# Second layer, five of six token blocks: down products of two periods as Strassen's seven, weights' sums in lighter periods

### What does this kernel compute?

```python
# q, k, v, alpha: (4, 8, 768, 48)
for t in range(S):
    state = alpha[:, :, t, :, None] * state + einsum('bhd,bhe->bhde', k[:, :, t], v[:, :, t])
    y[:, :, t] = einsum('bhd,bhde->bhe', q[:, :, t], state)
x = y.transpose(0, 2, 1, 3).reshape(3072, 384)
h = x @ w_in                        # (384, 2048)
x = (h / (1 + exp(-1.702 * h))) @ w_out     # (2048, 384), layer one
h = x @ w_in2
out = (h - tanh(h)) @ w_out2        # layer two
```

### Which lines change?

In the first five blocks of layer two the down products of two periods, for output channel blocks 0 and 1, are one 2 x 2 block product: weights (two hidden slices x two channel blocks of 128) by g (two hidden slices x two halves of 256 tokens). It is made as seven products (Strassen's in Winograd's form) of 128 x 128 by 256 columns, each still three fp32r matmuls; channel block 2 keeps its six matmuls of 512 columns. The seven sums stay in PSUM over the block (`PW`). VectorE makes four sums of g in each pair of periods and their low part, ScalarE their high part; the weights' sums are made once, from the last block of layer one on. At a block's end VectorE combines the seven sums in seven additions, after one copy by ScalarE. GH, GL and G get a second buffer, and the pair is issued two up products later.

```diff
+def paired(T):
+
+    return L1B <= T < L1B + L2B - 1
+
+
 def products_order():
 
     order, pending = [], []
     for N in range((L1B + L2B) * NF):
         order.append(("up", N))
-        late = {128: 4, 256: 3}.get(width(N // NF), 1)
-        while len(pending) >= late:
-            order.append(("down", pending.pop(0)))
-        pending.append(N)
-    return order + [("down", N) for N in pending]
+        T, f = divmod(N, NF)
+        if paired(T):
+            if N % 2:
+                order += pending
+                pending = [("pair", N - 1)]
+        else:
+            late = {128: 4, 256: 3}.get(width(T), 1)
+            if T == L1B + L2B - 1 and f < 4:
+                late = 2
+            if pending and pending[0][0] == "pair":
+                order += pending
+                pending = []
+            while len(pending) >= late:
+                order.append(pending.pop(0))
+            pending.append(("down", N))
+    return order + pending
 
 
 PRODUCTS = products_order()
...
+def place(N):
+
+    if N >= L1B * NF:
+        return N // 2 % 2, slice(N % 2 * TB, (N % 2 + 1) * TB)
     w = width(N // NF)
     n = N % NF % (2 * TB // w)
-    return slice(n * w, (n + 1) * w)
+    return 0, slice(n * w, (n + 1) * w)
+
...
+        PW = [pX[0][:, 2, :], pX[0][:, 3, :], pZ[0][:, 0, :], pZ[0][:, 1, :], pZ[0][:, 2, :], pZ[0][:, 3, :], pX[1][:, 2, :]]
...
+        def at(buffers, N):
+            b, c = place(N)
+            return buffers[b][:, c]
+
+        def pair_of(N):
+
+            return (N - L1N) // 2
...
             def w_low2(side, F):
                 pool.wait_ge(whi2_done[side], F + 1)
+                if side:
+                    pool.wait_ge(s_step, 4 * (F // 2 + 1))
                 nc.gpsimd.tensor_tensor(slice_of(side, 1, F), w_raw(side, F), slice_of(side, 0, F).bitcast(F32), ALU.subtract
...
+            def down_pair(N):
+
+                T, f = divmod(N, NF)
+                k, n = f // 2, pair_of(N)
+                pe.wait_ge(gl_done, N + 2 - L1P)
+                pe.wait_ge(tlo_done, n + 1)
+                if T == L1B:
+                    pe.wait_ge(wlo2_done[1], f + 2)
+                    pe.wait_ge(slo_done, k + 1)
+                if k == 0:
+                    pe.wait_ge(o_copied, KC * T)
+
+                def w(F, m):
+                    return [wout(part, F, m) for part in U2]
+
+                def s_of(i):
+                    return [x[:, k, i, :] for x in (Shi, Slo)]
+
+                def g(M, h):
+                    return [at(x, M)[:, h * TB // 2:(h + 1) * TB // 2] for x in (GHs, GLs)]
+
+                def t_of(i):
+                    return [x[n % 2][:, i, :] for x in (Thi, Tlo)]
+
+                sevenths = ((w(f, 0), g(N, 0)), (w(f + 1, 0), g(N + 1, 0)), (s_of(3), g(N + 1, 1)), (w(f + 1, 1), t_of(3)),
+                            (s_of(0), t_of(0)), (s_of(1), t_of(1)), (s_of(2), t_of(2)))
+                for i, (wt, x) in enumerate(sevenths):
+                    for a, b in ((0, 0), (1, 0), (0, 1)):
+                        nc.tensor.matmul(PW[i], wt[a], x[b], start=(k == 0 and i % 2 == 0 and a + b == 0),
+                                         stop=(k == NF // 2 - 1 and b == 1), skip_group_check=True)
+                for F in (f, f + 1):
+                    wt, x = w(F, 2), [at(x, N + F - f) for x in (GHs, GLs)]
+                    for a, b in ((0, 0), (1, 0), (0, 1)):
+                        last = nc.tensor.matmul(pO[2], wt[a], x[b], start=(F == 0 and a + b == 0),
+                                                stop=(F == NF - 1 and b == 1))
+                last.then_inc(o_done, 2)
...
-                    nc.scalar.activation(GH[:, columns(N)], g_raw(N), ACT.Copy).then_inc(gh_done, 1)
+                    nc.scalar.activation(at(GHs, N), g_raw(N), ACT.Copy).then_inc(gh_done, 1)
+                if paired(T) and f % 2:
+                    n = pair_of(N)
+                    act.wait_ge(t2_step, 4 * (n + 1))
+                    nc.scalar.activation(Thi[n % 2][:], Traw[n % 2][:], ACT.Copy).then_inc(thi_done, 1)
                 if N in queries_at:
                     plain_queries(queries_at[N])
                 if 6 <= N < NF + 2:
...
                         act.wait_ge(o_done, M + 1)
-                        for m in range(KC) if M < L1N else (0, 2):
+                        if M >= L1N:
+                            nc.scalar.activation(SUMS[:, 0, :], PW[0], ACT.Copy).then_inc(p1_copied, 1)
+                        for m in range(KC) if M < L1N else (2,):
                             copy_block(M // NF, m)
                 if f == x_at(T) and PLAIN <= T + 1 < ALLB:
                     x_high(T + 1)
                 for side, F in enumerate((N - (L1B - 1) * NF - 3, N - (L1B - 1) * NF - 4)):
                     if 0 <= F < NF:
                         w_high2(side, F)
+                k, odd = divmod(N - (L1B - 1) * NF - 5, 2)
+                if 0 <= k < NF // 2 and not odd:
+                    act.wait_ge(s_step, 4 * (k + 1))
...
+            def w_sums(k):
+
+                f = 2 * k
+                for F in (f, f + 1):
+                    dve.wait_ge(w2_loaded[1][F % 2], 16 * (k + 1))
+                a11, a21 = (w_raw(1, f)[:, m * P:(m + 1) * P] for m in U2)
+                a12, a22 = (w_raw(1, f + 1)[:, m * P:(m + 1) * P] for m in U2)
+                out = [Sraw[:, k, i, :] for i in range(4)]
+                nc.vector.tensor_tensor(out[0], a21, a22, ALU.add).then_inc(s_step, 1)
+                nc.vector.tensor_tensor(out[2], a11, a21, ALU.subtract).then_inc(s_step, 1)
+                dve.wait_ge(s_step, 4 * k + 1)
+                nc.vector.tensor_tensor(out[1], out[0], a11, ALU.subtract).then_inc(s_step, 1)
+                dve.wait_ge(s_step, 4 * k + 3)
+                nc.vector.tensor_tensor(out[3], a12, out[1], ALU.subtract).then_inc(s_step, 1)
+
+            def w_sums_low(k):
+                dve.wait_ge(shi_done, k + 1)
+                nc.vector.tensor_tensor(Slo[:, k, :, :], Sraw[:, k, :, :], Shi[:, k, :, :].bitcast(F32), ALU.subtract
+                                        ).then_inc(slo_done, 1)
+
+            def g_sums(N):
+
+                n = pair_of(N)
+                (b11, b12), (b21, b22) = ([g_raw(M)[:, h * TB // 2:(h + 1) * TB // 2] for h in U2] for M in (N, N + 1))
+                out = [Traw[n % 2][:, i, :] for i in range(4)]
+                dve.wait_ge(g_done, N + 2)
+                nc.vector.tensor_tensor(out[0], b12, b11, ALU.subtract).then_inc(t2_step, 1)
+                nc.vector.tensor_tensor(out[2], b22, b12, ALU.subtract).then_inc(t2_step, 1)
+                dve.wait_ge(t2_step, 4 * n + 1)
+                nc.vector.tensor_tensor(out[1], b22, out[0], ALU.subtract).then_inc(t2_step, 1)
+                dve.wait_ge(t2_step, 4 * n + 3)
+                nc.vector.tensor_tensor(out[3], out[1], b21, ALU.subtract).then_inc(t2_step, 1)
+
+            def g_sums_low(N):
+                n = pair_of(N)
+                dve.wait_ge(thi_done, n + 1)
+                nc.vector.tensor_tensor(Tlo[n % 2][:], Traw[n % 2][:], Thi[n % 2][:].bitcast(F32), ALU.subtract
+                                        ).then_inc(tlo_done, 1)
+
+            def copy_paired(T):
+
+                step = 6 * (T - L1B)
+                dve.wait_ge(p1_copied, T - L1B + 1)
                 if T > L1B:
                     dve.wait_ge(out_stored, 32 * (T - L1B))
-                nc.vector.tensor_copy(by_batch(O[:, 1, :]), pO[1][:].rearrange("p (u z t) -> p u z t", z=2, t=C)
-                                      ).then_inc(o_copied, 1)
+                _, p2, p3, p4, p5, p6, p7 = PW
+                p1, u2, u3, u4 = (SUMS[:, i, :] for i in range(4))
+
+                def out(m, h):
+                    return by_batch(O[:, m, :])[:, 2 * h:2 * h + 2, :, :]
+
+                def tokens(x):
+                    return x.rearrange("p (u z t) -> p u z t", z=2, t=C)
+
+                def add(dst, in0, in1, op=ALU.add):
+                    return nc.vector.tensor_tensor(dst, in0, in1, op)
+
+                add(u2, p1, p6).then_inc(sum_step, 1)
+                add(out(0, 0), tokens(p1), tokens(p2)).then_inc(sum_step, 1)
+                dve.wait_ge(sum_step, step + 1)
+                add(u3, u2, p7).then_inc(sum_step, 1)
+                add(u4, u2, p5).then_inc(sum_step, 1)
+                dve.wait_ge(sum_step, step + 4)
+                add(out(1, 0), tokens(u3), tokens(p4), ALU.subtract).then_inc(sum_step, 1)
+                add(out(1, 1), tokens(u3), tokens(p5)).then_inc(sum_step, 1)
+                dve.wait_ge(sum_step, step + 6)
+                add(out(0, 1), tokens(u4), tokens(p3)).then_inc(o_copied, 2)
...
                 else:
                     dve.wait_ge(sg_done, N + 1 - L1N)
                     nc.vector.tensor_tensor(g_raw(N), pH(N), SG[N % 2][:], ALU.subtract).then_inc(g_done, 1)
-                    g_low(N)
-                    if f == 0 and T > L1B:
-                        copy_block(T - 1)
```

(76 more changed lines are left out.)

### Where does the old version spend its time?

One profiled execution on the slowest core, in us unless ns is written; L12 is line 12 of the kernel. 1 busy time (PEld: TensorE's weight loads), 2 busy tenths in 40 slices (PEclk: granted clock), 3 DMA queues, 4 the chain that ended last, 5 costly groups with the idle time before them and its releaser, 6 DMA issues.

```text
span 974.1 us, 22270 instructions
## 1 busy us (share of the span) xinstructions
PE 951.4 (98%) x9364; PEld 823.0 (84%) x9364; DVE 548.1 (56%) x1348; ACT 334.1 (34%) x683; POOL 283.0 (29%) x314
## 2 busy tenths in 40 slices
PE   5899999999999999999999999999999999999998
PEld 5789999999999988888888888888888888888886
DVE  7879997878888877776221223334334343343332
ACT  2342333332332332333234554333333333333332
POOL 2565655556556554444001542000000000000000
PEclk9999999999999999999999999999999999999999
DMA  7933232423323432321103332020020010200000
GB/s 156 262 82 88 56 86 48 112 51 80 84 61 62 115 64 47 103 50 22 36 38 126 96 96 74 0 65 1 1 66 1 24 41 1 65 1 1 33 1 33
DMA packets 136533, 59.07 MB, mean 61 GB/s; under 512 B 114288, under 2 KB 131824, under 8 KB 136432
## 3 DMA queue, kind: packets, MB, share of 16 engines
q1 hardware_dynamic: 133616, 55.54, 22.8%
q10 hardware_dynamic: 2816, 2.10, 0.7%
HBM read 43.45 MB, written 14.16 MB: 59 GB/s over the span
## 4 chain that ended last, share of the span: by engine, by line
PE 91%; DVE 3%; DMA 3%; SPq 1%; POOL 1%; issue 1%; ACT 1%; ACTq 0%; DVEq 0%; POOLq 0%
PE pX L760 38%; PE pZ L784 26%; PE pX L784 14%; PE pX L624 2%; PE pZ L719 2%; PE pZ L652 2%; PE pZ L610 1%; PE pZ L662 1%; DMA k<-k_t 1%; PE pX L755 1%; PE pX L638 1%; DVE scores L1065 1%; PE pZ L710 1%; SPq L323 1%; DVE w_lo L1071 1%; POOL r L518 1%
## 5 line engine op out<-in xcount | busy, mean ns | idle before, releaser
L760 PE MATMUL pX<-x_hi,w_hi 128*128 128x512 f32 (+2 forms) x624 | 227.9, 365 | 0.7 <-ACT g L913 0.7
L760 PE MATMUL pX<-x_hi,w_lo 128*128 128x512 f32 (+2 forms) x624 | 227.5, 365 | 0.0
L760 PE MATMUL pX<-x_lo,w_hi 128*128 128x512 f32 (+2 forms) x624 | 227.5, 365 | 0.0
L1081 DVE TENSOR_TENSOR g_lo<-g,g_hi 128x512 fp32r<-128x512 f32 (+2 forms) x208 | 133.3, 641 | 155.0 <-ACT g_hi L922 154.8
L1179 DVE TENSOR_TENSOR g<-pX,sg 128x512 f32<-128x512 f32 x96 | 66.3, 691 | 177.7 <-ACT sg L915 177.7
L784 PE MATMUL pZ<-g_hi,w_hi 128*128 128x512 f32 (+2 forms) x414 | 151.0, 365 | 0.0
L784 PE MATMUL pZ<-g_lo,w_hi 128*128 128x512 f32 (+2 forms) x414 | 150.9, 365 | 0.0
L784 PE MATMUL pZ<-g_hi,w_lo 128*128 128x512 f32 (+2 forms) x414 | 150.9, 364 | 0.0
L922 ACT ACTIVATE g_hi<-g 128x512 fp32r<-128x512 f32 (+2 forms) x208 | 121.3, 583 | 78.0 <-DVE g L1179 74.5
L913 ACT ACTIVATE g<-pX 128x512 f32<-128x512 f32 (+3 forms) x144 | 65.7, 456 | 212.6 <-PE pX L760 175.8
L760 PEld LDWEIGHTS pX<-x_hi,w_hi 128*128 128x128 f32 x624 | 117.6, 188 | 17.8 <-ACT g L913 1.1
(11 more groups left out here) (100 smaller groups left out, 1137.4 us busy)
## 6 DMA issues: line engine op xcount, KB each, us to landing
v<-v_l SPq DMA_DIRECT2D x96, 48.0 KB, 2.6
x_raw<-hidden SPq DMA_DIRECT2D x6, 768.0 KB, 5.8
attn_out<-y SPq DMA_DIRECT2D x94, 48.0 KB, 1.9
out_t<-o SPq DMA_DIRECT2D x10, 384.0 KB, 3.4
alpha<-a_t SPq DMA_DIRECT2D x24, 128.0 KB, 3.0
r<-q_t SPq DMA_DIRECT2D x24, 128.0 KB, 3.0
k<-k_t SPq DMA_DIRECT2D x24, 128.0 KB, 3.0
w_raw<-w_in SPq DMA_DIRECT2D x16, 192.0 KB, 2.4
```

The source lines that it names most:

```text
L760: last = nc.tensor.matmul(pH(N)[:, 0:w], win(wp, f, m), XS[T % 2][xp][:, m, 0:w], start=(n == 0), stop=(n == len(terms) - 1))
L1081: nc.vector.tensor_tensor(GL[:, columns(N)], g_raw(N), GH[:, columns(N)].bitcast(F32), ALU.subtract).then_inc(gl_done, 1)
```

### How long did it take before?

| | |
|---|---|
| time, median of 3 | 976.02 us |
| the profiled execution: its own time, its span | 975.9 us, 974.1 us |
| busy PE, PEld (matmul, weight load) | 951.4 us (98%), 823.0 us (84%) |
| busy VectorE, ScalarE, GpSimd | 548.1 us (56%), 334.1 us (34%), 283.0 us (29%) |
| granted TensorE clock, mean | 0.997 |
| PE's share of the chain that ended last | 91% |
| up products (L760), PE busy | 227.9 + 227.5 + 227.5 us |
| down products (L784), largest six groups, PE busy | 151.0 + 150.9 + 150.9 us and 79.5 + 75.5 + 75.5 us |

### Faster or slower?

The edit hardly moved the run time (-0.23%).

The changed kernel takes 973.71 us, the median of 12 runs, beside 975.74 us for the kernel before in the same runs; the ratio is 0.9977, with a 95% interval of 0.9966 to 0.9988. By the ratio it is faster by 2.2 us (1.2 to 3.3); the two medians differ by 2.0 us. The profiled execution has a span of 971.0 us.

The account below looks back on a forecast made before the run. TensorE was taken to bound layer two, busy all 80 us from 640 to 720 us. 976.0 - 7.7 (fewer columns) + 2.4 (boundary waits) = 970.7 us, 80% range 968.0 to 974.5 us.

Parts of the forecast that it names:

- The step of a 256-column matmul: TensorE, layer two's pairs: 0.120 us a matmul, so 2.71 us become 2.52 us a pair, 7.7 us saved over 40 pairs.
- the way to a slower kernel that was named: TensorE's 256-column matmuls: at 0.13 us each the gain is gone, about 979 us; chance of slower by over 0.2%: 0.09.
- No steady wait of the pairs: VectorE in layer two: about 5.7 us of work fits a pair's 7.96 us, so TensorE does not steadily wait.
- The boundary waits: Ends of paired blocks: VectorE's seven additions end at 8.5 us, pair due at 8.0: some 0.6 us at four boundaries, 2.4 us.
- The step that failed: Making of the weights' sums: claimed to have slack, like the last boundary, with no wait added to the forecast time.

### Why the forecast missed: the columns gave what was expected, the first block took most of it back

Forecast were 970.7 us (968.0 to 974.5), a gain of 5.3 us. Measured were 973.71 us beside 975.74, a ratio of 0.9977 (0.9966 to 0.9988), or 2.2 us: the direction was right, the size less than half. The main cause of what was measured: 40 pairs of periods save 7.1 us of TensorE's columns, and TensorE waits 6.2 us in layer two where it did not wait at all before, 4.5 of them in the first paired block.

- **The step of a 256-column matmul** was put at 0.120 us, and 12 matmuls of 512 for 21 of 256 columns at a gain of 0.19 us a pair, 7.7 us in all. It measured 0.12 us in the changed kernel, and 7.98 us in place of 8.16 for a pair with its up products. The step shows in the whole of layer two as well: the time from its first to its last tanh, less what TensorE's matmuls start later than their usual distance (the excess), is 380.5 to 380.6 us in the changed kernel and in seven variants of it with the same products, against 387.6 before: 7.1 us. This term was right to 0.6 us, and the way to a slower kernel that was named, a step of 0.13 us, did not come about. The Trainium skill, "TensorE: Matmul & The Clock Gate", section "Back-to-back issue gap", gives N / 2.4 + 2.5 ns for the isolated gap of a single matmul, 109 and 216 ns, and about 131 ns for 512 columns in a stream with a weight load before each matmul. The traces, with a weight load before each, have 120 and 227 ns, so they agree with neither and are far from the second. A saving worked out from the isolated gaps would be 12 x 216 - 21 x 109 = 303 ns a pair, as an estimate, where 0.18 us were measured.
- **No steady wait of the pairs** was right from the second paired block on: 5.7 us of VectorE's work fit into 7.98 us, and the excess beside the boundaries is 0.3 us.
- **The boundary waits** were put at 0.6 us each, 2.4 us; they are 0.34 us each, 1.4 us. VectorE's seven additions take 2.7 us as forecast, but they begin earlier than was put. In one boundary the pair starts at 652.62 us, 0.27 late, so the second up product ended 7.96 us before 652.35, at 644.4; the additions begin 5.4 us behind it where 5.8 had been put, and end at 651.19 + 1.28 = 652.47 us:

```profile
649.75 0.42 DVE L1236 TENSOR_TENSOR sums<-sums,pZ 128x256 f32<-128x256 f32 x1
...
651.19 1.28 DVE L1236 TENSOR_TENSOR o<-sums,pZ 128x256 f32<-128x256 f32 x3
652.39 0.68 DVE L1337 TENSOR_TENSOR g<-pX,sg 128x512 f32<-128x512 f32 x1
```

- **The step that failed** was the sentence that the making of the weights' sums has slack, and with it that the first block is like the others, with the low part of g's sums 5.8 us behind the second up product and 8 us to go. Its waits were put at nothing and measured 4.5 us. It has five things that the others lack:

  - The last down product of layer one. No pair stands before the first, only this product and two up products, so that 6.1 us are to go and not 8; and ScalarE's second tanh waits 1.32 us for this product, which still reads the buffer that the new g will take. The low part is ready at 585.42 us, 7.5 us behind the second up product, where the pair was due at 583.97.
  - The last bank copies of layer one. ScalarE makes three of them behind the high part of g's sums, and TensorE waits 1.6 us for them.
  - The roundings of the last weights' slices on ScalarE, two to a period.
  - The last set of weights' sums, for which VectorE waits. The slice that it needs is only requested when ScalarE's rounding, late by those copies, has freed its place, at 586.5 us, and it lands 2.5 us later, at 589.1; counted from the first tanh the request comes 10.5 us later here and 9.5 us later in a variant in which the copies stand out of the way.
  - GpSimd's low parts beside VectorE's sums: one sum of 128 x 128 took 1.13 us beside them and 0.29 without.

  In the trace of the changed kernel, ScalarE and the first matmul of the first pair, then VectorE:

```profile
580.16 0.60 ACT L1003 ACTIVATE sg<-pX 128x512 f32<-128x512 f32 x1 [1.32 <-PE pZ L833]
...
583.11 1.06 ACT L1014 ACTIVATE t_hi<-t_raw 128x1024 fp32r<-128x1024 f32 x1 [0.96 <-DVE t_raw L1212]
584.08 0.58 ACT L972 ACTIVATE o<-pX 128x512 f32<-128x512 f32 x1
584.55 1.08 ACT L972 ACTIVATE o<-pZ 128x512 f32<-128x512 f32 x2
585.51 0.95 ACT L956 ACTIVATE w_hi<-w_raw 128x384 fp32r<-128x384 f32 x2
585.77 0.36 PE L865 MATMUL pX<-g_hi,w_hi 128*128 128x256 f32 x1 [1.64 <-ACT o L972]
```

```profile
589.17 0.29 DVE L1189 TENSOR_TENSOR s_raw<-w_raw 128x128 f32<-128x128 f32 x1 [0.98 <-DMA w_raw<-w_out]
589.38 1.13 DVE L1190 TENSOR_TENSOR s_raw<-w_raw 128x128 f32<-128x128 f32 x1
...
591.55 0.68 DVE L1337 TENSOR_TENSOR g<-pX,sg 128x512 f32<-128x512 f32 x1
...
595.03 1.23 DVE L1217 TENSOR_TENSOR t_lo<-t_raw,t_hi 128x1024 fp32r<-128x1024 f32 x1
```

ScalarE's copies (L972) end at 585.63 us, and the first pair starts at 585.77, 1.8 us late. VectorE begins the weights' sums at 589.17 us, behind 0.98 us of waiting for the transfer, and so ends the low part of g's sums (L1217) at 596.26 us, and the second pair starts at 596.36, 1.9 us late.

That these waits are the lost gain, and not a sign of it, is shown by taking them away. With the waits of a pair split, so that its 15 matmuls that need no sums of g come first, and six of these ahead of the wait for the seven banks, the kernel took 0.9952 of the time before, and from layer two's first tanh to its last 383.6 us in place of the changed kernel's 386.7. With the weights' last sums later and ScalarE's copies and roundings in its idle time besides, it took 968.59 us beside 975.66 (0.9929), and the excess was 0.9 us. With the first block left as it was and nothing else changed, it took 0.9948 of before (0.9936 to 0.9961), faster than with five blocks (0.9966 to 0.9988). With only the last down product of layer one issued one up product earlier, so that the copies were out of the way, the stretch between the tanhs fell by 1.1 us and not by the 1.8 of the wait, since the first pair had two reasons to be late, the copies until 585.63 us and the low part of g's sums until 585.42 us in the changed kernel's trace. With that edit only 4.1 us were to go, and the pair was 2.0 us late for the low part.

- **The end** was not forecast: from the last tanh on, 9.1 us before (three traces), 8.3 us in the changed kernel. An 8 KB packet of the instruction queue falls among the last stores in the one and not in the other. With more instructions on three engines and the same work, the kernel before had no such packet and an end of 8.5 us. From the issue of the last store to the last landing it was 3.5 to 3.6 us with the packet and 2.73 to 2.76 us without it, in all thirteen traces. By these traces the 0.8 us goes with a fetch's place in time; no part of the change aims at it, and the times of the runs are too close to show it.

The sum is then -7.1 + 6.2 - 0.8 = -1.7 us, inside the measured 1.2 to 3.3 us of gain. The 0.5 us between -1.7 and the -2.2 of the ratio was not traced to a cause; the first part, to layer two's first tanh, ended anywhere from 575.4 to 579.4 us, with and without the change. Nine of the thirteen traces had a fall of the granted clock to 0.5 for 3.4 or 6.8 us in their first 65 us; the four without one lie at 575.4 to 576.6 us.

### What carries over to other kernels?

Judge a stage by its first block and its boundaries as well as by its steady state: here the first block alone, with last copies, last roundings and a late transfer, took back 4.5 of 7.1 us. Add up an engine that must keep pace as the chain of its program order, idle times for its partner included: ScalarE was busy for less than half of the stretch from 602 to 648 us, yet in the first block, with two more roundings a period, it lagged behind TensorE, and once those roundings stood in its idle times no pair but the first waited. Place the waits inside a group of products where each product needs its operand, products with early operands first: that alone removed all boundary waits.

### What was not expected of the hardware?

- VectorE's tensor_tensor with both inputs in SBUF takes longer beside GpSimd's: 128 x 256 elements took 1.03 and 1.23 us while GpSimd subtracted 128 x 384 blocks, and 0.42 us when it did not. It looks like waiting and not like sharing: in all eight cases in layer two, in six traces, in which such an instruction of 256 columns began during one of GpSimd's, it ended 0.28 us after that one's end, however much of it was left. The Trainium skill, "GPSIMD Engine Reference", section "Specifications", says that the two engines share SBUF interfaces, with contention for instructions with two SBUF inputs; the traces agree.
- An idle time of TensorE of 1.8 us in the middle of dense work was followed, some 1.4 us after work began again, by a granted clock of 0.52 for 3.3 us in one trace, and by none in four other traces with a wait of 1.6 to 1.8 us in the same place; it cost 1.5 us. In the first 65 us five falls came during or right behind idle times of 1.8 to 2.9 us, and four came without any over 0.7 us. That the idle time brings the fall is not shown.
- The fetch of instructions takes part in the end of a kernel: one packet of 8 KB among the last stores went with 0.6 to 0.8 us more from the last tanh to the end.
